# Attention, fallback and experts in one block of programs; a last routing group of two tiles; unrolled expert steps

**Profile.** One profiled execution on the slowest core, in us unless ns is written; L12 is line 12 of the kernel. 1 busy time (PEld: TensorE's weight loads), 2 busy tenths in 40 slices (PEclk: granted clock), 3 DMA queues, 4 the chain that ended last, 5 costly groups with the idle time before them and its releaser, 6 DMA issues.

```text
span 1033.4 us, 12468 instructions
## 1 busy us (share of the span) xinstructions
PE 823.9 (80%) x4650; PEld 682.1 (66%) x4651; DVE 498.2 (48%) x901; ACT 345.9 (33%) x676; POOL 128.3 (12%) x126
## 2 busy tenths in 40 slices
PE   0059500299899999808999999997999999999997
PEld 0034200168788888706888888885898989898987
DVE  1599999949586854443455445444211111111110
ACT  6921102143534433314445234523122222222221
POOL 0201100000000402220000000000232322232232
PEclk9999855599898999957999999998999999999999
DMA  9944300555636354422441244122300000000000
GB/s 384 354 120 153 107 0 0 128 157 146 173 101 179 106 130 138 170 82 93 153 153 56 97 152 152 38 84 62 122 18 14 23 8 24 8 31 1 31 1 31
DMA packets 47704, 102.84 MB, mean 100 GB/s; under 512 B 11809, under 2 KB 30114, under 8 KB 45346
## 3 DMA queue, kind: packets, MB, share of 16 engines
q1 hardware_dynamic: 41474, 81.97, 25.5%
q0 software_dynamic: 5632, 18.94, 5.2%
q10 hardware_dynamic: 544, 1.20, 0.5%
HBM read 64.12 MB, written 18.95 MB: 80 GB/s over the span
## 4 chain that ended last, share of the span: by engine, by line
PE 53%; issue 1%; DMA 0%; ACT 0%; DVE 0%; SPq 0%; POOL 0%; DVEq 0%
PE moe_bank L1520 17%; PE moe_bank L1522 17%; PE moe_bank L1521 17%; PE moe_bank L1528 1%; DMA x_in<-x_sorted 0%; ACT x_in L1367 0%; POOL out L1344 0%; DVE xT_lo L1442 0%; ACT hid_hi L1378 0%; ACT xT_hi L1373 0%; DVE w_lo L1452 0%; ACT stage L1427 0%; DVE hid_lo L1448 0%; SPq L1283 0%; SPq L1286 0%
## 5 line engine op out<-in xcount | busy, mean ns | idle before, releaser
L1511 DVE TENSOR_TENSOR u_sb<-x_in,moe_bank 128x512 f32<-128x512 f32 x48 | 33.0, 687 | 230.0 <-PE moe_bank L1522 230.0
L1520 PE MATMUL moe_bank<-xT_hi,w_hi 128*128 128x512 f32 x312 | 124.5, 399 | 1.4 <-DVE xT_lo L1442 1.4
L1522 PE MATMUL moe_bank<-xT_hi,w_lo 128*128 128x512 f32 x312 | 124.1, 398 | 0.0
L1521 PE MATMUL moe_bank<-xT_lo,w_hi 128*128 128x512 f32 x312 | 123.9, 397 | 0.0
L1337 POOL TENSOR_TENSOR hid_lo<-u_sb,hid_hi 128x512 fp32r<-128x512 f32 x48 | 62.2, 1295 | 422.0 <-ACT hid_hi L1400 422.0
L915 PE MATMUL bank<-early_w_out,early_w3T 128*128 128x384 f32 x128 | 45.1, 509 | 66.3 <-DMA early_w_out<-w_out 62.9
L907 PE MATMUL bank<-consts 128*128 128x512 f32 x40 | 19.6, 646 | 81.4 <-DVE gates L812 81.4
L915 PEld LDWEIGHTS bank<-early_w_out,early_w3T 128*128 128x128 f32 x128 | 24.7, 197 | 85.8 <-issue 64.4
L1415 ACT COPY x_in<-moe_bank 128x512 f32<-128x512 f32 x48 | 28.1, 586 | 151.5 <-PE moe_bank L1522 151.5
L1378 ACT ACTIVATE hid_hi<-moe_bank 128x512 fp32r<-128x512 f32 x56 | 33.5, 598 | 132.9 <-PE moe_bank L1522 132.9
L1520 PE MATMUL moe_bank<-hid_hi,w_hi 128*128 128x512 f32 x168 | 67.8, 403 | 7.5 <-issue 7.5
(11 more groups left out here) (169 smaller groups left out, 1703.1 us busy)
## 6 DMA issues: line engine op xcount, KB each, us to landing
stage<-w SPq DMA_DIRECT2D x14, 1536.0 KB, 6.8
ks<-mags SPq DMA_DIRECT2D x48, 144.0 KB, 3.0
x_sorted<-early_zero POOLq DMA_DIRECT2D x8, 772.0 KB, 21.8
qs<-gates SPq DMA_DIRECT2D x42, 146.2 KB, 4.9
x_in<-x_sorted SPq DMA_DIRECT2D x7, 772.0 KB, 4.4
gates<-a_re SPq DMA_DIRECT2D x4, 1170.0 KB, 12.2
gates<-a_im SPq DMA_DIRECT2D x4, 1170.0 KB, 14.6
spare<-k SPq DMA_DIRECT2D x4, 1152.0 KB, 6.5
```

Source lines behind the costliest of these rows:

```text
L1511: nc.vector.tensor_tensor(u_sb[:, f % 2], a_sb[:, f % 2], bank_b[f % 2][:, :], ALU.mult).then_inc(u_ready, 1)
L1520: nc.tensor.matmul(out, l_hi, r_hi, start=first, stop=False)
L1521: nc.tensor.matmul(out, l_hi, r_lo, start=False, stop=False)
L1522: return nc.tensor.matmul(out, l_lo, r_hi, start=False, stop=last)
```

**Timings so far.**

| | before |
|---|---|
| median of three runs | 1033.29 us (1031.09 to 1033.72) |
| profiled execution, its own time | 1035.26 us |
| its span | 1033.4 us |
| TensorE matmul busy | 823.9 us (80%) |
| VectorE busy | 498.2 us (48%) |
| ScalarE busy | 345.9 us (33%) |
| GpSimd busy | 128.3 us (12%) |
| mean granted TensorE clock | 0.925 |

**Task.**

```python
def _attn_ref(q, k, v, a_re, a_im):            # 4 batches, 8 heads, 768 steps, 48 wide
    mag = np.sqrt(a_re * a_re + a_im * a_im)
    scale = np.minimum(mag, 0.999) / (mag + 1e-06)
    a_re_n, a_im_n = (a_re * scale, a_im * scale)
    for t in range(S):
        new_re = ar * S_re - ai * S_im
        new_im = ar * S_im + ai * S_re
        S_re, S_im = (new_re + outer(k[t], v[t]), new_im)
        y[:, :, t] = q[t] @ S_re

def _moe_ref(x, modality_id, w_gate, modality_bias, w1, w2):   # x: 3072 x 384, E = 8, F = 1024
    logits = x @ w_gate + modality_bias[modality_id]
    e_idx = np.argmax(logits, axis=1)
    gate_w = softmax(logits)[e_idx]
    for e in range(E):
        mask = e_idx == e
        out[mask] = gate_w[mask, None] * (np.maximum(x[mask] @ w1[e], 0.0) @ w2[e])

def _moe2_ref(x, w1, w2, w3, w_out):
    return ((x @ w1) * (x @ w2) @ w3) @ w_out
```

**Patch.** The three blocks become one, in which each engine goes through its three programs without a meeting of the engines between them. The last batch is routed in two groups, of four tiles and of two. The first expert comes from the counts of two batches, and its `w1` is split into high and low parts in slots 8 to 12 of the last batch. Hot and rank sums are fp32r. The first row block is loaded as soon as all scatters are in, without the table; it comes in four transfers of 128 rows, scaled and turned one by one. The expert loop becomes 13 steps written out, the first six without a test and the others each inside the `If` of the one before. Eight matmuls on constants run ahead of the first step, and two fewer ahead of attention.

```diff
+    late = NT - 2
+    L.groups = [*((b * NB, (b + 1) * NB) for b in range(B - 1)), (NT - NB, late), (late, NT)]
...
     def choose(r):
-        dve.wait_ge(R.kept, (r + 1) * R.per_batch)
+        t0, t1, n, cols = tiles_of(r)
+        dve.wait_ge(R.kept, R.kept_at[r])
...
     def first():
+        dve.wait_ge(R.rank_read, B - 2)
...
-        nc.vector.tensor_copy(L.table[0:1, L.FIRST:L.FIRST + 1], L.scal[0:1, 1:2]).then_inc(R.first_ready, 1)
+        ts(L.scal[:, 10:11], first_of, -1.0, ALU.mult, float(E), ALU.add)
+        ts(L.scal[:, 11:12], L.scal[:, 10:11], float(B * NB * CH), ALU.mult)
+        nc.vector.tensor_copy(L.table[0:1, L.FIRST:L.FIRST + 2], L.scal[0:1, 10:12]).then_inc(R.first_ready, 1)
...
+def split_w1_hi(nc, L, stage, f, ready):
+    cols = slice(f * P, (f + 1) * P)
+    nc.scalar.copy(L.w1_hi[:, :, cols], stage[:, :, cols]).then_inc(ready, 1)
...
 # attention, ScalarE, last batch
+                    elif 8 <= slot < 12:
+                        if slot == 8:
+                            act.wait_ge(W.w1_in, DMA)
+                        for f in (2 * (slot - 8), 2 * (slot - 8) + 1):
+                            split_w1_hi(nc, L, L.stage1, f, W.w1_hi_ready)
...
# attention, VectorE, last batch
                     if slot == 2:
                         V.choose(b - 1)
+                    elif slot == 3:
+                        V.first()
                     elif slot == 8:
-                        V.first()
-                    elif slot == 9:
                         V.gate(b - 1)
                         V.place(b - 1)
...
+                    elif slot == 12:
+                        V.choose(b)
+                    elif slot == 13:
+                        V.gate(b)
+                    if 9 <= slot < 13:
+                        for f in (2 * (slot - 9), 2 * (slot - 9) + 1):
+                            split_w1_lo(nc, dve, L, L.stage1, f, W.w1_hi_ready, f + 1, W.w1_lo_ready)
...
-            V.choose(B - 1)
-            V.gate(B - 1)
-            V.read_rank(B - 1)
+            V.choose(B)
+            V.read_rank(B - 1, late_rank)
             V.place(B - 1)
+            V.gate(B)
+            V.read_rank(B, rank, True)
+            V.place(B)
             V.tables()
...
-            pe.wait_ge(qt_ready, 2)
-            keep_busy(14, bank_scores[0])
+            pe.wait_ge(qt_ready, 1)
+            keep_busy(12, bank_scores[0])
...
-            route_ranks(nc, pe, L, R, B - 1, rank)
+            route_ranks(nc, pe, L, R, B - 1, late_rank)
+            route_ranks(nc, pe, L, R, B, rank)
...
# experts
-        block = ctx.enter_context(nc.Block())
+        def each_step(eng, first, step):
+
+            def go(j):
+                if j < NB:
+                    step(j)
+                    go(j + 1)
+                elif j < NS:
+                    run = eng.value_load(table[0:1, L.RUN + j:L.RUN + j + 1], min_val=0, max_val=1)
+                    with eng.If(run != 0):
+                        step(j)
+                        go(j + 1)
+
+            eng.wait_ge(R.table_ready, 1)
+            go(first)
...
             def load_x(row):
-                sp.dma_start(x_in[:, :, :], io["x_sorted"][bass.ds(row, BLOCK), :].rearrange("(q p) c -> p q c", p=P)
-                             ).then_inc(x_loaded, DMA)
+                for q in range(BT):
+                    sp.dma_start(x_in[:, q], io["x_sorted"][bass.ds(row + q * CH, CH), :]).then_inc(x_loaded[q], DMA)
...
             def turn_x(j):
-                pe.wait_ge(x_scaled, j + 1)
-                for k in range(KD):
-                    for q in range(BT):
+                for q in range(BT):
+                    pe.wait_ge(x_scaled, j * BT + q + 1)
+                    for k in range(KD):
...
             def hidden(j):
-                pe.wait_ge(xT_lo_ready, j * KD + KD)
...
                     for k in range(KD):
+                        if f == 0:
+                            pe.wait_ge(xT_lo_ready, j * KD + k + 1)
...
             pe.wait_ge(ident_in, DMA)
+            for _ in range(8):
+                nc.tensor.matmul(bank_hid[0][:, :], ident, L.const[:, 0:BLOCK], start=True, stop=True)
             turn_x(0)
             hidden(0)
...
-            with pe.Fori(0, NS - 2) as i:
-                with pe.If(runs(pe, i + 2)):
-                    output(i + 1, 0, i * KD + 1)
-                    turn_x(i + 2)
...
+            each_step(pe, 1, step)
...
# build
+        first = attention(nc, sem, io, shapes, L, R, W)
+        general = recurrence(nc, sem, io, shapes, L, R, W)
+        last = experts(nc, sem, io, shapes, L, R, W)
+        block = ctx.enter_context(nc.Block())
...
+        @block.tensor
+        def _(pe):
+            for part in (first, general, last):
+                part[4](pe)
```

More of the change, by code:

```diff
@@ L240, in fma, with tiles_of, work, over_e @@
         done(nc.vector.scalar_tensor_tensor(out=out, in0=a, scalar=s1, in1=b, op0=op0, op1=op1))
+    def tiles_of(r):
+        t0, t1 = L.groups[r]
+        return t0, t1, t1 - t0, slice(t0 % NB, t0 % NB + t1 - t0)
+    def work(r):
+        n = tiles_of(r)[2]
+        return [*(L.work[:, i, 0:n] for i in range(4)), *(L.c6[:, i, 0:n] for i in range(4))]
+    def over_e(a, n):
+        return a.unsqueeze(2).broadcast_to([P, n, E])
+    def over_i(a, n):
+        return a.unsqueeze(1).broadcast_to([P, n, E])
     def biases():
         dve.wait_ge(R.consts_in, 3 * DMA)
+        done(nc.vector.memset(L.e8[:, 7], 0.0))
+        done(nc.vector.tensor_copy(L.sums[:, 0:P], L.rcst("before")))
+        done(nc.vector.tensor_copy(L.sums[:, P:2 * P], L.rcst("ones")))
         full = [P, L.bias_tok.shape[1], E]
@@ L361, in route_ranks @@
     NB, E = L.parts[0].shape[1], L.shapes["w1"][0]
-    ones = L.rcst("ones")
+    t0, t1 = L.groups[r]
+    n = t1 - t0
+    before, ones = L.sums[:, 0:P], L.sums[:, P:2 * P]
     pe.wait_ge(R.hot_ready, r + 1)
-    nc.tensor.matmul(rank[:, 0:NB * E], L.rcst("before"), L.hot[:, r].rearrange("p c e -> p (c e)"), start=True, stop=True,
+    nc.tensor.matmul(rank[:, 0:n * E], before, L.hot[:, t0:t1].rearrange("p c e -> p (c e)"), start=True, stop=True,
                      skip_group_check=True)
-    for i in range(NB - 1):
-        nc.tensor.matmul(rank[:, (i + 1) * E:NB * E], ones, L.hot[:, r, i:i + 1].broadcast_to([P, NB - 1 - i, E]),
+    for i in range(n - 1):
+        nc.tensor.matmul(rank[:, (i + 1) * E:n * E], ones, L.hot[:, t0 + i:t0 + i + 1].broadcast_to([P, n - 1 - i, E]),
                          start=False, stop=True, skip_group_check=True)
     if r:
-        nc.tensor.matmul(rank[:, 0:NB * E], ones, L.acc[:, r - 1:r].broadcast_to([P, NB, E]), start=False, stop=True,
+        nc.tensor.matmul(rank[:, 0:n * E], ones, L.acc[:, r - 1:r].broadcast_to([P, n, E]), start=False, stop=True,
                          skip_group_check=True)
@@ L415, in attention @@
     WIDE = 2 * D
[L417 to L424, removed]
+    with ExitStack() as room:
+        psum = [room.enter_context(nc.psum_tensor(f"bank{i}", [P, 512], F32)) for i in range(8)]
         const, guard, shift, gates, mags, spare = L.const, L.guard, L.shift, L.gates, L.mags, L.spare
@@ L579, in _, with scalar @@
                 sp.wait_ge(ks_in[m], B * DMA * n_ks)
-            route_weights(sp, L, io, sp.value_load(L.table[0:1, L.FIRST:L.FIRST + 1], min_val=0, max_val=E - 1), w1_in, w2_in)
-        @block.scalar
-        def _(act):
+            route_weights(sp, L, io, sp.value_load(L.table[0:1, L.FIRST:L.FIRST + 1], min_val=0, max_val=E - 1), W.w1_in, W.w2_in)
+            sp.dma_start(L.moe_ident[:, :], io["const"][:, 0:P]).then_inc(W.ident_in, DMA)
+        def scalar(act):
             act.wait_ge(shift_ready, 1)
@@ L660, in prepare @@
                     route_exp(nc, act, L, R, b - 1)
-                elif b == B - 1 and slot == 4:
-                    route_exp(nc, act, L, R, b - 1)
+                elif b == B - 1:
+                    if slot == 4:
+                        route_exp(nc, act, L, R, b - 1)
+                    elif slot == SLOTS - 1:
+                        route_exp(nc, act, L, R, b)
+                    elif 8 <= slot < 12:
[3 more added lines that the diff above has]
+                            split_w1_hi(nc, L, L.stage1, f, W.w1_hi_ready)
             def keep_rows(g):
@@ L699, in _, with gpsimd @@
             keep_rows(B * NU * NCH - 1)
-            route_exp(nc, act, L, R, B - 1)
-        @block.gpsimd
-        def _(pool):
+            route_exp(nc, act, L, R, B)
+        def gpsimd(pool):
             nc.gpsimd.memset(shift[:, :], MAG_EPS).then_inc(shift_ready, 1)
@@ L716, in _, with vector @@
             pool.wait_ge(zero_stored, E * DMA)
-            for r in range(B):
+            for r in range(B + 1):
                 route_scatter(nc, pool, L, io, R, r)
-        @block.vector
-        def _(dve):
+        def vector(dve):
             for b in range(B):
@@ L1009, in recurrence @@
     HN = N2 // 2
-    with ExitStack() as ctx:
-        def sem(name):
```

(143 more changed lines are left out.)

229 lines of the change are left out of this document (104 added, 125 removed).

**Outcome.** The kernel now needs 1.9% less time.

| | before | after |
|---|---|---|
| median of eight runs | 1032.09 us (1030.41 to 1033.72) | 1011.82 us (1010.45 to 1017.37) |
| ratio, 95% interval | | 0.981 (0.9792 to 0.9829) |
| profiled execution: own time, span | 1035.26 us, 1033.4 us | 1011.48 us, 1009.7 us |

A forecast was written before the change was run, and what follows sets the result against it. TensorE's order was taken to bound the kernel. Load 12 us and first matmul 3 us make 15, constant matmuls about 1, loop's end 5 and 1; 1 lost to splits offsets attention's start. Sum 22 us: 1011 us, range 1004 to 1018.

The forecast's parts named there:

- The load asked for 12 us sooner after attention's end: Between attention's last rows and the first row load: load asked for at about 449 rather than 461, 12 us.
- 3 us less from the load to the first expert matmul: First load to first expert matmul, 10.8 us before: loads, scaling and turning by 128 rows take 3 us away.
- 1 us of clock from the eight constant matmuls: Ahead of the first expert matmul: eight constant matmuls keep the clock up, about 1 us more gained.
- The loop's end: End of expert steps: leaving the nest at the first failing test gives 5 us back, and 1 us of clock.
- The early split of `w1`: Last batch: brings nothing by itself; eight splits on ScalarE and VectorE between TensorE's operands lose 1 us.
- The way to slower: ScalarE stopping in slot 8 for late weights, and a costly far jump: 25 us for both, 1036 us; slower 0.03.
- The shorter start of attention: Ahead of attention's first matmul: gives about the 1 us that the splits lose in the last batch.

**Why the prediction was right, and where its sum was not.**

1011 us were forecast and 1011.82 measured. The largest terms came as told, but that the number fits so well is luck: a gain of 5 to 7 us that the sum had at about 1, and a cost of 3.9 us that it lacked, nearly cancelled. The main cause of the gain is the way from attention's last matmul to the first row load, 26.59 us before and 12.77 after, 9.9 us net of what comes back at the end of the kernel. Most of it is the single block: with three blocks put back (both kernels without the constant matmuls) this way was 8.3 us longer, 20.94 against 12.64 us, and the end 3.95 us shorter. The other 5.65 us are left over and were not tested alone: 0.59 us is a cut at a slightly later matmul, and by the traces 3.9 us are scatters issued sooner behind the last logits, with two tiles to route instead of six.

- The load asked for 12 us sooner after attention's end (449 instead of 461): right, and a little small. It was 13.8 us: scatters were issued until 10.6 us behind attention's last matmul (440.28 - 429.73), where I had reckoned with 12, and their rows landed 2.0 us later and not 2.5. But the forecast took all of the block end for a gain. The kernel before paid there 4.1 us in which GpSimd's DRAIN, its record at the end of a block, ran on for 48 issued DMAs, at 0.083 us each, and one block only moves this to the end: the way from the last matmul to the end rose from 6.23 to 10.14 us, and fell to 6.2 again with three blocks. This is a step of the prediction that failed: a cost put off was counted as a cost removed, and the sum was 3.9 us too good there.
- 3 us less from the load to the first expert matmul, forecast from loads by 128 rows: right in size, 3.15 us (10.76 to 7.61). The sum put all of it down to loading, scaling and turning by 128 rows. 2.1 us of it hang on the early split: with the split put back behind attention alone, this stretch took 9.69 us, since VectorE began the low parts of `w1` only 4.8 us behind the table.
- 1 us of clock from the eight constant matmuls ahead of the expert steps: not there. With them left out alone the kernel took 1012.15 us, and the stretch behind the load 7.78 instead of 7.61 us. They raise the granted clock to 0.98 in the transposes, but behind the first expert matmul it stands at the lower level for 3.1 us with them and 3.3 us without.
- The loop's end, 5 us and another 1 us of clock: 4.64 us less idle, and TensorE's steps put back into a loop alone cost 4.2 us, with the idle time at 7.51 us again. Of the 1 us of clock 0.36 us at most came, the whole shortening of the way from there to the last matmul: the matmuls behind the idle time run at the lower level for 3.4 us instead of 4.2. The mechanism is as told: places not needed take about 1.4 us each to skip in the loop, 6 of them are skipped, and nested steps need one failing test. The far jump out of the nest is there (3.43 us in TensorE's sequencer records, from 675.57) and for the most part hidden behind matmuls issued before it and the wait for the low parts, the last of which ends at 679.48. The two table loads come behind the jump, from 679.06, and the first matmul at 680.54: these 1.06 us are what the jump and the loads together still cost. The page Advanced Engine Details and Errata of the Trainium skill, section Control Flow Timing, gives about 108 ns for a compare-and-branch; this case's trace differs: 0.21 us for each one taken in the loop before, 0.07 to 0.08 for one not taken, and 3.4 us for the one that leaves the nest. The measurement decides.
- The early split of `w1`, taken to bring nothing by itself and to cost 1 us in the last batch: both terms were too small. It brings the 2.1 us above, and in attention it costs more than that: ScalarE stops 4.07 us in slot 8 for weights that are still landing, TensorE waits 2.97 us behind it, and the granted clock falls to its lower level from 408.8 to 415.6 us. With `w1` split after attention, and nothing else changed, the kernel took 1008.55 us, ratio 0.9756 (0.9734 to 0.9778) to the kernel before, against 0.981 (0.9792 to 0.9829): faster without this part of the change. The way to slower that was named in the prediction, ScalarE stopping in slot 8, did happen; it was just not large: 3.3 us on the whole by the medians, 5.6 by the ratios.
- The shorter start of attention, forecast at about 1 us: the term that was most mis-sized. I took two constant matmuls for the whole of it. The change also lets TensorE start them after the first transposed part instead of the second, and attention's first matmul came 6.83 us sooner. This part alone in the kernel before gave a ratio of 0.9953 (0.9933 to 0.9974), 4.9 us; the old start put back in the changed kernel cost 6.7 us by the medians. The constant matmuls, 14 of them over 14 us at about 1 us each, stood on the path themselves: they were queued behind the condition and ahead of the first real matmul. They now start 6.3 us sooner, and the first real matmul waits 1.0 us for a transfer behind them.

Against the gain of the start, forecast 4 to 6 us too small, stand the 3.9 us of the end, the 1 us of the constant matmuls, most of the 1 us of clock, and an attention that grew by 1.4 to 1.95 us where 1 was forecast. So the time was met better than its parts.

How much of attention's time is the split's doing isn't settled to the microsecond. Among the six profiled executions that hold the whole last-batch routing of the change, attention took 216.6 (split behind it), 219.0, 221.0, 221.8, 222.9 and 225.7 us. In all five with the split inside, ScalarE waits 3.3 to 4.1 us for `w1` and TensorE 2.2 to 3.0 us behind it. The lower clock behind that wait is in four of the five, for 3.4 to 6.9 us; in the one of 219.0 us, that with the old start of attention, the clock did not fall. So the wait belongs to the split, the clock only mostly, and earlier stretches at the lower clock come and go as well. Only the direction, and the ratio of the timed runs, are firm.

**What to carry to other kernels.**

Before a synchronisation point is removed, look at what each engine did in it: a wait for the slowest engine goes away, but work like GpSimd's DRAIN (0.083 us for each DMA issued) only moves, and at the end of this kernel nothing hid it. Matmuls on constants that are there for the clock are work on the path as soon as they are queued ahead of real ones, and the condition in front of them is a condition on the whole kernel. Work put into the slots of a bounded stage must not wait there for a transfer: one wait of 4.07 us on ScalarE, 35% busy in the last batch before the change, stopped TensorE, 96% busy there, and in four of five profiles the clock fell too.

**What the hardware showed that I had not expected.**

- GpSimd's DRAIN took 2.02 us with 24 DMAs issued since the one before and 5.96 us with 72, and ended 4.0 to 4.1 us behind the last issue with 48. This held in all eight kernels run here, each at the block ends that it has.
- A branch over a long unused stretch of code kept an engine's sequencer for 3.3 to 4.2 us (TensorE: 4.17 in the kernel before and 3.46 after over the recurrence, 3.43 out of the nest; VectorE 4.05 between its branch and its next instruction), against 0.21 us for a taken branch inside the loop. Why it takes that long isn't shown by these traces.
- An indirect store's record on GpSimd is 0.96 us, but the chain shows 3.00 us from its issue until its rows have landed. This agrees with the Trainium skill, Perfetto Trace Analysis, section DMA Instruction — SWDGE (GPSIMD), by which the record of such an instruction ends with the making of descriptors and not with the move of the data.
